# A fused attention and MoE kernel: the tile pipeline one step longer, raw weights loaded in halves, 32 slices on 18 steps

## The edit

- The tile pipeline: PE's transposes of tile t move to the end of step t+2, the pT copy and the product with the values to step t+3. ACT's step begins with the pT copy and the first g cast; exp comes after the taking of the first slice, then the second g cast, the output copy, the copy of scores, and penalise between the two casts of raw pieces. DVE scales the output at the end of its step, behind `guard_sum`, and takes the second slice of the step before ahead of `invert_sum`.
- The raw units come in two DMAs of two pieces, each with its own semaphore: the first one step, the second two steps after the split of the unit before began. Units 0 and 1 of the split order are stored two steps after their split began, units 2 and 3 in steps 19 to 22 (`KEEPS`).
- The slices: 32 on 18 steps, from step 4 of a quarter to step 3 of the next; 14 steps have two, four (`SECOND_ALONE`) one. PE runs the slices of its own step number, so the first runs at step 22 in place of 21. `keep_clock` runs until step 21 in place of 17. Fetches are worked out from the places: each one step after the last slice that used the slot. Two more steps at the end.
- Outputs: `split_output` of the first half in step 17 and its subtraction in step 0 of the next quarter (both 15 before), of the second half in step 3 (2 before). The sums are cast in step 6 and subtracted in two halves in steps 7 and 8 (both in step 3 before). The first logits products run in step 80 between two slices (74 before); the sums of the third quarter are split in step 78 (73 before).

```diff
+FIRST_SLICE = 4
+SECOND_ALONE = (2, 7, 11, 16)
+PLACES = [(i, second) for i in range(NT) for second in range(2) if second or i not in SECOND_ALONE]
-STEPS = range(ALL + NT + 3)
+STEPS = range(ALL + NT + 5)
-          13: ("up", 3), 15: ("down", 3), ALL + 14: ("up", 4), ALL + 18: ("down", 4)}
+          13: ("up", 3), 15: ("down", 3), ALL + 17: ("up", 4), ALL + 21: ("down", 4)}
+KEEPS = {19: ("up", 2), 20: ("down", 2), 21: ("up", 3), 22: ("down", 3)}
...
-    quarter, p = step // NT - 1, 2 * (step % NT - 2) + second
-    return (quarter,) + SLICES[p] if quarter >= 0 and p >= 0 else None
+    quarter, place = (step - FIRST_SLICE) // NT - 1, ((step - FIRST_SLICE) % NT, second)
+    return (quarter,) + SLICES[PLACES.index(place)] if 0 <= quarter < QUARTERS and place in PLACES else None
...
+            def load_half(stream, n, source, half):
+
+                parts = slice(half * PARTS // 2, (half + 1) * PARTS // 2)
+                need(sp, lo_split[stream], PARTS * (n - 1) + PARTS // 2 * (half + 1))
+                sp.dma_start(raw[stream][:, parts, :], source[:, parts, :]).then_inc(loaded[stream][half], 16)
...
-                begun = split_at(step - 3)
-                if begun:
-                    stream, n = begun
-                    if n < UQ:
+                if split_at(step - 1):
+                    stream, n = split_at(step - 1)
+                    load_split(stream, n + 1, 0)
+                if split_at(step - 2):
+                    stream, n = split_at(step - 2)
+                    load_split(stream, n + 1, 1)
+                    if n < SLOTS:
                         keep_unit(stream, n)
-                    load_split(stream, n + 1)
+                if step in KEEPS:
+                    keep_unit(*KEEPS[step])
...
 (PE)
-                silu_slice(slice_at(step - 1, 0))
-                if step < NT:
+                silu_slice(slice_at(step, 0))
+                if step < NT + FIRST_SLICE:
                     keep_clock(ps_m[:, 1, 0:P], 4)
+                if 0 <= step - 3 < ALL:
+                    weigh_values(step - 3)
...
-                if old:
-                    transpose_probs(step - 2)
-                if step == ALL + 2:
+                if step == ALL + 8:
...
-                silu_slice(slice_at(step - 1, 1))
-                if step < NT:
+                silu_slice(slice_at(step, 1))
+                if step < NT + FIRST_SLICE:
                     keep_clock(ps_m[:, 1, 0:P], 6)
+                if 0 <= step - 2 < ALL:
+                    transpose_probs(step - 2)
                 transpose_head(head_at(step + 2), units_by(step - 3))
-                if old:
-                    weigh_values(step - 2)
...
 (ACT)
-                g_high(slice_at(step - 2, 0))
+                if 0 <= step - 3 < ALL:
+                    copy_pT(step - 3)
+                g_high(slice_at(step - 1, 0))
+                if step % NT == 3 and NT <= step < ALL + NT:
+                    split_output(step // NT - 1, 2)
+                take_slice(slice_at(step, 0))
+                if 0 <= step - 2 < ALL:
+                    exp_scores(step - 2)
+                g_high(slice_at(step - 1, 1))
                 if 0 <= step - 3 < ALL:
                     copy_output(step - 3)
-                if 0 <= step - 2 < ALL:
-                    exp_scores(step - 2)
-                take_slice(slice_at(step - 1, 0))
                 if step + 1 < ALL:
                     copy_scores(step + 1)
-                if 0 <= step - 2 < ALL:
-                    copy_pT(step - 2)
-                g_high(slice_at(step - 2, 1))
                 split_pieces(pieces_at(step, 0))
-                split_pieces(pieces_at(step, 1))
                 if 0 <= step - 1 < ALL:
                     penalise(step - 1)
-                take_slice(slice_at(step - 1, 1))
+                split_pieces(pieces_at(step, 1))
+                take_slice(slice_at(step, 1))
                 copy_kq(head_at(step + 2))
-                if step % NT == 15 and step < ALL:
+                if step % NT == 17 and step < ALL:
                     split_output(step // NT, 0)
-                if step % NT == 2 and NT <= step < ALL + NT:
-                    split_output(step // NT - 1, 2)
-                if step % NT == 3 and 2 * NT < step < ALL:
+                if step % NT == 6 and 2 * NT < step < ALL:
                     sums_high(step // NT - 2)
...
 (DVE)
+                if new:
+                    remove(step, 1)
+                take_slice(slice_at(step, 0))
+                if 0 <= step - 2 < ALL:
+                    guard_sum(step - 2)
                 if 0 <= step - 3 < ALL:
                     scale_output(step - 3)
-                if new:
-                    remove(step, 1)
-                take_slice(slice_at(step - 1, 0))
-                if 0 <= step - 2 < ALL:
-                    guard_sum(step - 2)
...
 (POOL)
+                if step % NT == 3 and NT <= step < ALL + NT:
+                    output_lows(step // NT - 1, 2)
+                g_low(slice_at(step - 1, 0))
+                g_low(slice_at(step - 1, 1))
...
+                if step % NT == 0 and 0 < step < ALL + NT:
+                    output_lows(step // NT - 1, 0)
+                if step % NT in (7, 8) and 2 * NT < step < ALL:
+                    sums_low(step // NT - 2, step % NT - 7)
```

More of the change, by code:

```diff
@@ L129, in fetches_at @@
 def fetches_at(step):
[L131 to L138, removed]
+    return [(stream, n) for stream in ("up", "down") for n in range(SLOTS, NU1)
+            if step_of(stream, n - SLOTS, UF - 1) + 1 == step]
 def slices_done(n, d):
@@ L272, in build @@
         logits_t_done, logits_copied = sem("logits_t_done"), sem("logits_copied")
-        loaded = {"up": sem("wu_loaded"), "down": sem("wd_loaded")}
+        loaded = {s: [sem("w_" + s + "_loaded" + str(i)) for i in range(2)] for s in ("up", "down")}
         hi_split = {"up": sem("wu_hi_split"), "down": sem("wd_hi_split")}
@@ L335, in load_head, with load_split @@
                     sp.dma_start(q_nat[:, :, c, :], q_h[b, h, z]).then_inc(arrived, 16)
+            def load_half(stream, n, source, half):
+                parts = slice(half * PARTS // 2, (half + 1) * PARTS // 2)
+                need(sp, lo_split[stream], PARTS * (n - 1) + PARTS // 2 * (half + 1))
+                sp.dma_start(raw[stream][:, parts, :], source[:, parts, :]).then_inc(loaded[stream][half], 16)
             def load_unit(stream, n, source):
-                need(sp, lo_split[stream], PARTS * n)
-                sp.dma_start(raw[stream][:, :, :], source).then_inc(loaded[stream], 16)
-            def load_split(stream, n):
+                for half in range(2):
+                    load_half(stream, n, source, half)
+            def load_split(stream, n, half):
                 if n < UQ:
-                    load_unit(stream, n, (w_in_u if stream == "up" else w_out_u)[SPLIT_ORDER[n]])
+                    load_half(stream, n, (w_in_u if stream == "up" else w_out_u)[SPLIT_ORDER[n]], half)
                 else:
-                    load_unit(stream, n, (w1_u if stream == "up" else w2_u)[0, n - UQ])
+                    load_half(stream, n, (w1_u if stream == "up" else w2_u)[0, n - UQ], half)
             def keep_unit(stream, n):
@@ L368, in _ @@
             load_head(0, 2)
-            load_split("up", 0)
-            load_split("down", 0)
+            for stream in ("up", "down"):
+                for half in range(2):
+                    load_split(stream, 0, half)
             for step in STEPS:
@@ L513, in silu_slice @@
                         pe.wait_ge(acc_set, KD * qr + m + 3)
+                    elif qr:
+                        pe.wait_ge(acc_added, KD * (qr - 1) + m + 3)
                     if m == 0:
@@ L557, in _ @@
             for step in STEPS:
-                old = 0 <= step - 2 < ALL
-                silu_slice(slice_at(step - 1, 0))
-                if step < NT:
+                silu_slice(slice_at(step, 0))
+                if step < NT + FIRST_SLICE:
                     keep_clock(ps_m[:, 1, 0:P], 4)
+                if 0 <= step - 3 < ALL:
+                    weigh_values(step - 3)
                 if step + 1 < ALL:
@@ L751, in split_pieces @@
                 for stream, n, piece in pieces:
+                    if piece % (PARTS // 2) == 0:
+                        act.wait_ge(loaded[stream][piece // (PARTS // 2)], 16 * (n + 1))
                     if piece == 0:
-                        act.wait_ge(loaded[stream], 16 * (n + 1))
                         if n >= UQ and stream == "up":
@@ L940, in _ @@
                     search(step, 0)
+                take_slice(slice_at(step - 1, 1))
                 if 0 <= step - 3 < ALL:
@@ L946, in _ @@
                     remove(step, 0)
-                take_slice(slice_at(step - 2, 1))
-                if step - 1 > ALL:
-                    split_pieces(pieces_at(step - 1, 1))
                 if old:
@@ L956, in _ @@
```

(23 more changed lines are left out.)

8 lines of the change are left out of this document (3 added, 5 removed).

## What the kernel has to compute

```
scores = q @ k.T / 8                       # per batch and head, 576 x 576
mask   = scores >= (32nd largest of the row)
attn   = softmax(where(mask, scores, -1e9)) ; attn_out = attn @ v
x = attn_out as (1152, 512)
h = x @ w_in (512 x 2048);  g = h * sigmoid(h);  x = g @ w_out
logits = x @ w_gate (8 experts);  P = exp(logits - max)
8 rounds: P /= row sums; P /= column sums; P *= 1152 / 8
out = sum over e of P[:, e] * (relu(x @ w1[e]) @ w2[e])     # w1[e] 512 x 1024
```

## Where the time went without the edit

| | |
|---|---|
| median of three runs | 1375.4 us |
| profiled execution | 1372.79 us, its span 1371.0 us |
| PE busy | 1280.5 us (93%) |
| DVE busy | 666.3 us (49%) |
| ACT busy | 463.2 us (34%) |
| POOL busy | 362.3 us (26%) |
| chain that ended last | PE 82%, POOL 6%, DVE 4%, issue 3% |

### Its profile

One profiled execution on the slowest core, in us unless ns is written; L12 is line 12 of the kernel. 1 busy time (PEld: TensorE's weight loads), 2 busy tenths in 40 slices (PEclk: granted clock), 3 DMA queues, 4 the chain that ended last, 5 costly groups with the idle time before them and its releaser, 6 DMA issues.

```text
span 1371.0 us, 21031 instructions
## 1 busy us (share of the span) xinstructions
PE 1280.5 (93%) x8029; PEld 1128.9 (82%) x8029; DVE 666.3 (49%) x1485; ACT 463.2 (34%) x960; POOL 362.3 (26%) x319
## 2 busy tenths in 40 slices
PE   6766699889979999999999999999999999999999
PEld 5654588678768789989989989988988988988997
DVE  6766899989998942642222222222222222222222
ACT  4544566566656633302202202211211211220210
POOL 2544343343433423302202202202211211211200
PEclk9988899989989999999999999999999999999999
DMA  4655525563633636201001101101101101100001
GB/s 122 208 204 189 197 71 197 168 211 93 256 137 131 250 129 240 93 31 62 31 31 62 34 27 61 61 1 61 61 0 61 61 2 59 61 27 34 0 0 69
DMA packets 72288, 130.12 MB, mean 95 GB/s; under 512 B 41376, under 2 KB 41376, under 8 KB 63008
## 3 DMA queue, kind: packets, MB, share of 16 engines
q1 hardware_dynamic: 72224, 129.27, 26.9%
HBM read 110.12 MB, written 19.14 MB: 94 GB/s over the span
## 4 chain that ended last, share of the span: by engine, by line
PE 82%; POOL 6%; DVE 4%; issue 3%; ACT 2%; DMA 2%; SPq 1%; ACTq 0%; DVEq 0%
PE banks L397 24%; PE banks L398 23%; PE banks L399 23%; PE banks L441 3%; PE banks L465 3%; POOL probs L1096 2%; PE banks L432 2%; PE banks L550 2%; DMA wu_raw<-in_moe_w_in_dram 2%; DVE stats L847 2%; DVE rest L858 1%; POOL wu_lo L1076 1%; POOL xt_lo L1102 1%; POOL wd_lo L1076 1%; PE banks L488 1%
## 5 line engine op out<-in xcount | busy, mean ns | idle before, releaser
L807 ACT ACTIVATE h_hi<-banks 128x384 fp32r<-128x384 f32 x192 | 94.5, 492 | 624.4 <-PE banks L399 624.4
L397 PE MATMUL banks<-x_lo,wu_hi 128*128 128x384 f32 x768 | 257.3, 335 | 0.0
L399 PE MATMUL banks<-x_hi,wu_hi 128*128 128x384 f32 x768 | 256.8, 334 | 0.0
L398 PE MATMUL banks<-x_hi,wu_lo 128*128 128x384 f32 x768 | 256.6, 334 | 0.0
L1076 POOL TENSOR_TENSOR wu_lo<-wu_raw,wu_hi 128x512 fp32r<-128x512 f32 x76 | 95.7, 1287 | 580.7 <-ACT wu_hi L748 573.8
L975 DVE SCALAR_TENSOR_TENSOR h_lo<-banks,h_hi 128x384 fp32r<-128x384 f32 x192 | 106.7, 557 | 281.3 <-ACT h_hi L807 281.3
L1017 DVE SCALAR_TENSOR_TENSOR y_acc<-banks,plan_e,y_acc 128x512 f32<-128x512 f32 x135 | 101.4, 751 | 272.3 <-PE banks L399 272.3
L397 PE MATMUL banks<-wd_lo,h_hi 128*128 128x512 f32 x576 | 227.2, 394 | 0.0
L399 PE MATMUL banks<-wd_hi,h_hi 128*128 128x512 f32 x576 | 227.0, 394 | 0.0
L398 PE MATMUL banks<-wd_hi,h_lo 128*128 128x512 f32 x576 | 227.0, 394 | 0.0
L847 DVE MAX8 stats<-rest 128x8 f32<-128x576 f32 x216 | 156.1, 750 | 0.1
(11 more groups left out here) (104 smaller groups left out, 1893.2 us busy)
## 6 DMA issues: line engine op xcount, KB each, us to landing
wu_raw<-in_moe_w_dram SPq DMA_DIRECT2D x16, 1024.0 KB, 5.1
wd_raw<-in_moe_w_dram SPq DMA_DIRECT2D x16, 1024.0 KB, 5.1
wu_hi<-kept_up_hi SPq DMA_DIRECT2D x14, 1024.0 KB, 5.4
wu_lo<-kept_up_lo SPq DMA_DIRECT2D x14, 1024.0 KB, 7.6
wd_hi<-kept_down_hi SPq DMA_DIRECT2D x14, 1024.0 KB, 5.4
wd_lo<-kept_down_lo SPq DMA_DIRECT2D x14, 1024.0 KB, 8.3
q_nat<-in_q_dram SPq DMA_DIRECT2D x64, 72.0 KB, 2.1
wu_raw<-in_moe_w_in_dram SPq DMA_DIRECT2D x4, 1024.0 KB, 10.3
```

Of the source, the lines that this page charges most:

```text
L397: pe.matmul(to, a_hi, b_lo, start=first, stop=False)
L398: pe.matmul(to, a_lo, b_hi, start=False, stop=False)
L399: return pe.matmul(to, a_hi, b_hi, start=False, stop=last)
L807: act.activation(h_hi[:, f, CH * c:CH * (c + 1)], ps_up[:, at % UBANKS, 0:CH], ACT.Relu).then_inc(h_hi_done, 1)
```

## A guess before measuring

PE at 93% bounds the kernel; time comes free in the attention steps before the experts. Tile 71 at 447.0 + 6.5 + 4.8 - 2.2 + 871.6 = 1327.7 us span, hence 1332 us; range 1322 to 1342, wider 1316 to 1355.

## On the chip

The edit saved 3.9% of the run time.

The changed kernel takes 1321.7 us (median of four runs, 1318.93 to 1323.0) against 1375.25; the ratio is 0.961, interval 0.9591 to 0.963, 53.5 us less where 43 were forecast.

The account below looks back on a forecast made before the run.

Parts of the forecast that it names:

- the first quarter's loop: First-quarter attention steps: serial path from exp to exp shortens from 6.93 us to a summed 6.0, taken as 6.2.
- the slice steps: 51 steps from tile 20 to 71: 5.95 us each, middle of 5.72 and 6.22, gaining 13.9 us.
- rival 4: First quarter and slice steps both near their lower ends, 5.9 and 5.75 a step: 15 us less, 1317; chance 0.09.
- Rival 2: First quarter stays at 6.93 a step through PE at low clock or a late half load: 1343; chance 0.10.
- Late weights: First quarter: 17.3 us of stalls, 13.7 of them ScalarE waiting for wu_raw, covered by issuing half loads earlier.
- single waits: Slice steps: xt_lo's subtraction before a quarter's first slice and the 2.67 us sums on POOL ahead of a lowering fall away.
- the wait for xt_lo: Quarter's start: PE no longer waits, since xt_lo is made in step 3, a whole step before step 4 wants it.
- The wait of PE's heads for VectorE's scaling: Slice steps: new wait of PE's head transposes, 0 to 1.5 us in four steps a quarter, taken as 0.3 each.
- The seam: From exp of tile 71 to the last spread sums: 5.4 us before, 5.4 to 8.6 after, taken 6.5.
- The two logits products: At the seam to the experts: between slices they run at 2.4 GHz, 2.2 us less than their former 5.00.
- The port rule: VectorE with two SBUF inputs and POOL reading SBUF share ports; the later is blocked, so reordering may lengthen the threshold product.
- rival 3: Threshold product falls under POOL's lowering in every step, 1.1 us each, 78 us in all: 1410; chance 0.04, shared with low clock.

Follow-up runs that it names:

- the last kernel: Changed kernel with slices on 16 steps, the 1e-9 addition left out, POOL's raw-piece subtractions one step later and sums' halves behind the lowering: 1304.19 us.
- 16-step kernel: Changed kernel with the 32 slices back on 16 of the 18 steps, two in each: 1314.56 us, against 1320.89 for the changed kernel on the same chip.
- f1: Changed kernel with slices on 16 steps, and the MLP sums cast in step 3 and subtracted there in one piece as before: 1318.15 us.
- f2: Changed kernel with slices on 16 steps, and the first half of a quarter's output cast and subtracted in step 15 as before: 1319.42 us.
- h1: Changed kernel with slices on 16 steps, and the old PE and ScalarE order, whole sums in step 3 and first output half in step 15: 1354.01 us.
- e4: Kernel before the change with only the weights' timing of the changed one: 1357.29 us, ratio to before 0.9881.

## Looking back

### Why the prediction was right, point by point

**The size.** The sign and the three places where time comes free were right; the sizes of the first quarter's loop and of the slice steps were too careful. The forecast of 1332 is 10.3 us above the measured 1321.7, and what came is close to rival 4, which had a chance of 0.09 and priced both stretches near their lower ends (5.9 and 5.75 a step, 1317): they are 5.97 and 5.79.

**The loop of the first quarter.** The sum of rows gave 6.0; measured 5.97 over 15 periods (89.58). That the two agree so well is in part luck. The sum went through penalise and the second cast and put the first subtraction under penalise; in the rows above POOL is still at the first subtraction when the second cast is ready. From the first cast (31.98) the second subtraction could start at 33.86 by the cast's path (33.17 and the same 0.69 as from the first cast to its subtraction) and starts about 33.9, when POOL is free. The two paths are within 0.1 us of each other, so the wrong one gave the right sum.

I took 6.2 for fear of PE, 3.4 us too much over 15 periods: PE is busy 72.74 of 89.58 us at full clock, 4.85 a step, where I had 5.6. Those 5.6 were taken from a stretch with a clock of 0.85. The clock of the first quarter followed the stalls: 0.94 in the kernel before with timely weights, 0.89 in the changed kernel with either the late weights or the old order, 1.00 as changed. Rival 2 is out. The undone order gave 17 us where the step had 14; some periods of 7.5 to 7.7 in place of 6.93 are the difference.

**Late weights.** Right in mechanism and size, 17.3 expected, 16 and 18 measured; ScalarE's waits for wu_raw are gone from the trace. The stores in steps 19 to 22 cost nothing that can be seen: tiles 15 to 20 take 23.9 us where 26.0 were forecast, and the first two periods are 4.5 and 3.6. The reason is probably that VectorE had run ahead in the slower quarter: in the last kernel, where it had not, the same steps take 26.26.

**Slice steps.** Forecast 5.95, measured 5.79, 8.2 us of the 10.6 by which the profiled span is below 1327.7 (the rest is 5.2 before tile 20, and 2.9 back in the seam). The number was nearly right for a partly wrong reason. I gave the gain to the spread and to single waits. The spread loses 6 us. Of the waits, the end-of-quarter work that f1 and f2 put back is alone worth 5, the order alone nothing; together they are worth 21, of which 15 are the old order with the first half of the output. The prediction never named that pair, and its 5.95, the middle of two bounds, could not show it. Of the 27 us between the kernel before with timely weights (318.61, on another chip) and the 16-step kernel (291.45), 21 are so explained. No run took the other 6 apart, but the traces place them at the quarter's start: tiles 35 to 40 and 53 to 58 take 12.1 us less in h1 than in the kernel before with timely weights (e4), and the stretches with the output's first half take 5.0 more. There the kernel before has the wait for xt_lo that the prediction named:

```profile
PE banks L441 <- ACT probs L684: 14.6, 15, 2.6
PE banks L397 <- POOL xt_lo L1102: 5.9, 2, 3.1
```

(Kernel before, PE's waits in tiles 20 to 71: us in total, times, longest.) The wait for xt_lo is there in e4 too, and in neither h1 nor the changed kernel.

The wait of PE's heads for VectorE's scaling, priced at 1.2 a quarter, shows 0.5 us in the 18 steps from tile 34:

```profile
PE banks L409 <- DVE g_f L926: 2.4, 2, 1.5
...
PE banks L422 <- DVE xt_f L907: 0.5, 1, 0.5
```

The first of these rows is a larger wait: an up slice that waits for VectorE to take the slice two before it. Larger still, 3.2 us in the same steps, is one that the prediction did not price: the product with the values waits for the pT copy.

**The seam.** Exp of tile 71 to the last sums 7.9 us (6.5 taken), and 875.7 from there (874.2 by the sum). The two logits products run at full clock, as forecast; 24 matmuls from 459.94 to 464.28, 4.3 us where they were 6.5 (the 2.2 of the forecast):

```profile
441.02 0.42 PE L495 MATMUL banks<-ident,stats 128*64 128x32 f32 x8
...
459.94 0.34 PE L409 MATMUL banks<-x_lo,gate_hi 128*128 128x384 f32 x1
```

**The port rule.** The rule of the Trainium skill, "SBUF — State Buffer", section "SBUF: two separate sides", is borne out by this trace. The threshold product did lengthen, to 0.61 to 0.76 us in most steps of the first quarter and to 1.0 to 1.2 in four steps of the sums, never in all: rival 3's mechanism is there at a small part of its price. The mean over all 72 tiles is 0.31 us, and it was 0.33 in the kernel before. In the first quarter it is free, because the loop through POOL sets the period: VectorE, these lengthenings included, is busy 87.11 of 89.58 us.

### What to carry to other kernels

A loop inside one step of a hand-written pipeline can be summed from start-to-start distances of rows, here within 0.1 us; sum every path through it, since the nearest rival path may be as long, and look for the instruction that closes it (here a subtraction queued ahead of the lowering) and put that one step later. Slack for late work and the late work itself can be worth little apart and much together (here 0 and 1.4 against 15), so price them as a pair, and undo them as a pair before saying what either brought. Where two engines are both at 93% or more, do not read the bound from the busy shares: add a known amount to one and see how much is paid.

### What was not expected of the hardware

A VectorE product of two elements per lane took 1.82 us (0.14 alone) beside POOL's subtraction of 2.66 us, in the kernel with the sums whole; both end at 245.8. That it ends with the POOL operation was expected; that two elements can cost as much as a large operation was not. The length is what is left of the POOL operation, in this row, in that at 262.39 and in the earlier trace rows:

```profile
243.09 2.66 POOL L1103 TENSOR_TENSOR x_lo<-x_acc,x_hi 128x1152 fp32r<-128x1152 f32 x1 [3.34 <-ACT x_hi L731]
...
243.95 1.82 DVE L882 TENSOR_TENSOR stats<-stats,factors 128x2 f32<-128x2 f32 x1
```

And a 0.15 us VectorE instruction between longer ones costs much less than it lasts: 51 fewer of them, 7.4 us by their records, took 2.2 us off its busy time, 0.04 each (some 0.5 us of the rest is that the threshold products became longer). The records of neighbours overlap. The addition of 0.15 us, here in the 16-step kernel, starts 0.09 us before its forerunner's end, and the next instruction follows 0.07 us after its start:

```profile
305.16 0.45 DVE L926 SCALAR_TENSOR_TENSOR g_f<-g_f,banks 128x288 f32<-128x288 f32 x1
305.52 0.15 DVE L887 TENSOR_SCALAR stats<-stats 128x1 f32<-128x1 f32 x1
305.59 0.75 DVE L862 MAX8 stats<-rest 128x8 f32<-128x576 f32 x1
```
